# Every third mark without its count, and the sum on ScalarE

### What is the reference?

```python
scores = scale * np.matmul(q, k.transpose(0, 1, 3, 2))      # 2 x 8 heads, 576 x 576, head_dim 64
kth = np.partition(scores, -32, axis=-1)[..., -32:-31]
scores = np.where(scores >= kth, scores, -1000000000.0)
attn = np.exp(scores - np.max(scores, axis=-1, keepdims=True))
attn = attn / (np.sum(attn, axis=-1, keepdims=True) + 1e-09)
attn_out = np.matmul(attn, v)
# x = attn_out, heads side by side: 1152 tokens x 512
# expert = argmax(x @ w_gate), 8 experts, capacity 288
# out = gate * relu(x @ w1[e]) @ w2[e]
```

### Which lines change?

Of the first 60 tiles, every third (the last of its group, 20 in all) is marked without the accumulator. ScalarE copies the marks into a spare bf16 tile with an accumulator output, which becomes the count; it does so nine steps of its loop after it copied that tile's scores. GpSimd's pick waits for the sums, and VectorE waits for a sum before it marks over the same buffer three tiles later.

```diff
+    SUMMED = ALL - 12
+    SUMS_AT = 9
...
+        def is_summed(n):
+
+            return n < SUMMED and n % 3 == 2
+
+        def sums_until(n):
+
+            return sum(1 for k in range(n) if is_summed(k))
...
                 pool.wait_ge(below_ready, TILES * g + tiles.stop)
+                if sums_until(TILES * g + tiles.stop) > 0:
+                    pool.wait_ge(below_summed, sums_until(TILES * g + tiles.stop))
...
+            def sum_below(n):
+                g, t = divmod(n, TILES)
+                act.wait_ge(below_ready, n + 1)
+                if n >= 2 * TILES:
+                    act.wait_ge(picked_ready, check_of(n - 2 * TILES) + 1)
+                nc.scalar.activation(summed[:, :], below[:, n % 3, :], ACT.Copy,
+                                     accum_out=count[:, g % 2, t:t + 1]).then_inc(below_summed, 1)
...
+                if s >= SUMS_AT and is_summed(s - SUMS_AT):
+                    sum_below(s - SUMS_AT)
...
+                    if n >= 3 and is_summed(n - 3):
+                        dve.wait_ge(below_summed, sums_until(n - 2))
+                    if is_summed(n):
+                        nc.vector.tensor_scalar(below[:, j, :], score_tile(n), tops[:, g % 2, t, FIRST - 1:FIRST], None,
+                                                ALU.is_lt).then_inc(below_ready, 1)
+                        continue
                     nc.vector.tensor_scalar(below[:, j, :], score_tile(n), tops[:, g % 2, t, FIRST - 1:FIRST], 0.0,
                                             ALU.is_lt, ALU.add, accum_out=count[:, g % 2, t:t + 1]).then_inc(below_ready, 1)
```

More of the change, by code:

```diff
@@ L101, in routed_topk_attention_moe @@
         rest = sb("rest", [P, 3, S])
+        summed = sb("summed", [P, S], BF16)
         next8 = sb("next8", [P, 2, TILES, 8])
@@ L231, in routed_topk_attention_moe @@
         below_ready = sem("below_ready")
+        below_summed = sem("below_summed")
         rest_ready = sem("rest_ready")
```

### What does the profiler show before the change?

The page is one execution under the profiler, slowest core; times in us unless marked ns, Lnnn a source line. Parts: engine busy times, 40 slices in busy tenths (PEclk is TensorE's granted clock), DMA queues, the critical chain, the costliest instruction groups (busy, mean ns, idle before and its releaser), DMA issues.

```text
span 444.5 us, 8787 instructions
## 1 busy us (share of the span) xinstructions
PE 397.0 (89%) x2813; PEld 345.1 (78%) x2813; DVE 287.5 (65%) x1401; ACT 238.8 (54%) x428; POOL 232.6 (52%) x225
## 2 busy tenths in 40 slices
PE   8867889789798897896989999999999999999993
PEld 7534557567677686786779889969999999999792
DVE  4999998999998999999989956401121212122110
ACT  3534567887888887878798883123121212131320
POOL 4334599789877898899899814402020202020310
PEclk9956659999999999999898999999999999999998
DMA  5330430060140320322100107969999667687400
GB/s 120 79 71 1 125 80 2 3 173 2 39 138 2 79 99 0 122 87 84 27 2 1 28 3 274 392 220 285 379 344 330 233 245 229 237 273 232 174 23 22
DMA packets 56355, 58.46 MB, mean 132 GB/s; under 512 B 37102, under 2 KB 37102, under 8 KB 56304
## 3 DMA queue, kind: packets, MB, share of 16 engines
q1 hardware_dynamic: 52912, 52.81, 37.7%
q0 software_dynamic: 2176, 4.73, 2.8%
q10 hardware_dynamic: 1216, 0.30, 0.3%
HBM read 45.99 MB, written 13.92 MB: 135 GB/s over the span
## 4 chain that ended last, share of the span: by engine, by line
PE 38%; POOL 4%; issue 3%; DVE 2%; ACT 2%; DMA 2%; SPq 0%; POOLq 0%; DVEq 0%; ACTq 0%
PE ps_s L974 14%; PE ps_s L992 11%; PE ps_o L735 4%; PE ps_t L705 2%; PE ps_o L949 2%; POOL probs L531 2%; PE ps_o L926 2%; POOL rest L526 1%; DMA dispatched<-x,r_slot 1%; PE ps_t L902 1%; ACT pT L1081 1%; PE ps_o L914 1%; DMA scores<-dispatched 1%; ACT probs L1063 1%; POOL dispatched L540 1%
## 5 line engine op out<-in xcount | busy, mean ns | idle before, releaser
L526 POOL TENSOR_TENSOR rest<-below,scores 128x576 f32<-128x576 f32 x69 | 96.0, 1408 | 42.1 <-DVE below L1277 42.1
L735 PE MATMUL ps_o<-v_aug,pT 128*128 128x128 f32 (+2 forms) x800 | 102.2, 277 | 0.0
L735 PEld LDWEIGHTS ps_o<-v_aug,pT 128*128 128x128 f32 (+1 forms) x800 | 95.4, 184 | 1.3 <-issue 1.3
L531 POOL TENSOR_TENSOR probs<-scores,probs 128x576 f32<-128x576 f32 x66 | 93.2, 1429 | 0.7 <-ACT probs L1057 0.7
L1178 ACT ACTIVATE scores<-ps_s 128x288 f32<-128x288 f32 x64 | 26.2, 410 | 103.4 <-PE ps_s L974 103.3
L705 PE MATMUL ps_t<-ident,probs 128*128 128x128 f32 x360 | 55.5, 287 | 22.8 <-ACT pT L1081 16.8
L1212 DVE MAX8 cand<-scores 128x8 f32<-128x96 f32 x432 | 72.1, 241 | 2.1 <-ACT scores L1031 2.1
L705 PEld LDWEIGHTS ps_t<-ident,probs 128*128 128x128 f32 x360 | 40.3, 145 | 38.3 <-ACT probs L1063 19.4
L974 PE MATMUL ps_s<-scores 128*128 128x192 f32 (+3 forms) x448 | 66.5, 306 | 0.0
L974 PEld LDWEIGHTS ps_s<-scores 128*128 128x128 f32 x448 | 64.4, 191 | 1.0 <-issue 0.7
L595 POOL DMA_INDIRECT out_dram<-yo,numbers x15 | 13.7, 916 | 95.7 <-DVE yo L1556 76.7
(11 more groups left out here) (166 smaller groups left out, 398.7 us busy)
## 6 DMA issues: line engine op xcount, KB each, us to landing
w_sb<-in_moe_w_dram SPq DMA_DIRECT2D x9, 2048.0 KB, 9.7
scores<-in_moe_w_dram SPq DMA_DIRECT2D x7, 2048.0 KB, 11.3
dispatched<-empty SPq DMA_DIRECT2D x18, 257.0 KB, 3.9
scores<-dispatched SPq DMA_DIRECT2D x21, 192.8 KB, 3.3
out_dram<-empty SPq DMA_DIRECT2D x9, 256.0 KB, 2.6
q_nat<-in_q_dram SPq DMA_DIRECT2D x16, 128.0 KB, 2.3
v_aug<-in_v_dram SPq DMA_DIRECT2D x16, 128.0 KB, 2.4
k_nat<-in_k_dram SPq DMA_DIRECT2D x14, 128.0 KB, 2.4
```

The costliest lines, as they stand in the source:

```text
L526: nc.gpsimd.tensor_tensor(rest[:, n % 3, :], below[:, n % 3, :], score_tile(n), ALU.mult).then_inc(rest_ready, 1)
L531: nc.gpsimd.tensor_tensor(probs[:, n % PROBS, 0:S], score_tile(n), probs[:, n % PROBS, 0:S], ALU.subtract).then_inc(masked_ready, 1)
L735: last = nc.tensor.matmul(dst, lhs, v_aug[:, g % 2, c, h, 0:width], start=(c == 0), stop=(c == TT - 1))
```

### How fast was the old version?

| | before |
|---|---|
| median of 3 runs | 446.08 us (445.88 to 447.22) |
| profiled execution, time / span | 446.2 / 444.5 us |
| busy PE, DVE, ACT, POOL | 397.0, 287.5, 238.8, 232.6 us |
| DVE busy in 60 to 100 / 100 to 140 / 140 to 180 / 180 to 220 us | 38.03 / 38.35 / 39.03 / 39.24 us |
| POOL busy in the same stretches | 34.41 / 35.28 / 33.28 / 34.74 us |
| ACT busy in the same stretches | 32.20 / 32.90 / 33.22 / 31.91 us |

### Faster or slower?

Change in run time: +1.5%.

The changed kernel takes 452.78 us (451.95 to 453.22, 4 runs) against 445.98 us for the kernel before: a ratio of 1.015, with a 95% interval of 1.012 to 1.0181. It is 6.8 us slower. The profiled execution took 453.22 us, with a span of 451.4 us.

What follows compares the result with a forecast made beforehand. The prediction took VectorE to bound the kernel up to about 214 us. Uncounted marks waiting for GpSimd would add 10.6 us at most, about 9 taken, to the time of the kernel before: 454.5 us, range 443.5 to 459.

Steps and rivals of the forecast that it cites:

- VectorE sets the time while the tiles are searched: Up to about 214 us VectorE, busy 38 to 39.6 of every 40 us, bounds the kernel and moves everything behind it.
- the uncounted form runs at two elements a cycle: Uncounted mark on VectorE: 0.51 us for 576 columns, 0.45 us of VectorE; alone that would give back 5.6 us.
- it then waits for a whole GpSimd instruction: Third mark of each group, due at 124.26, waits 0.81 us for GpSimd's first push-down, which ends at 125.07.
- The size per mark: Each uncounted third mark holds VectorE 1.26 us instead of 0.73; over 20 tiles 10.6 us at most, about 9 taken.
- The reason given for taking 9: About 9 us of loss instead of 10.6, since some groups find GpSimd late or idle.
- ScalarE has room for the sums: ScalarE, up to about 214 us, has room for twenty more copies.
- GpSimd absorbs its own delay: GpSimd idles 1.5 us before its group of push-downs, so its own delay is absorbed.
- The rival by which the 5.6 us would come through at 440.5 us: Uncounted marks run at two elements a cycle without waiting for GpSimd, saving 5.6 us; faster overall was given 0.25.

### Why was the prediction right?

The main cause of the 6.8 us is that the uncounted mark and an instruction of GpSimd take turns. The uncounted mark needs something that GpSimd holds while it runs, and the third mark of a group always falls into a push-down that has already begun. It takes 1288 ns on average there. With the same instruction moved to the first place of the group, where GpSimd mostly isn't yet at work, it takes 534 ns and the kernel 442.0 us, against 445.91 for the kernel before, timed beside it. With GpSimd held back until the third mark is done, it takes 594 ns and the kernel 444.28 us. The marks cost VectorE 9.5 us more than counted ones; a wait elsewhere that was 3.1 us shorter hid a part of that.

- That VectorE sets the time while the tiles are searched, so that what it loses moves everything behind it: right. The first mark after the last uncounted one starts at 220.19 us instead of 214.14, the first scatter of tokens at 275.37 instead of 269.34, and the span ends 6.9 us later: 6.05, 6.03 and 6.9 us. The last 0.9 us came behind the scatter, where TensorE was busy for 29.16 us of the next 30.66 instead of 30.09; what it waited for there was not tried.

- That the uncounted form runs at two elements a cycle, about 0.51 us for 576 columns and 0.45 us of VectorE: right. Beside an idle GpSimd it takes 0.52 us, and the next instruction starts 0.43 us after it. From 128 columns (283 ns after the change) to 576 that is 0.53 ns an element, against 1.04 for MAX8. The Trainium skill, in "VectorE: DVE Perf Modes", section "The perf-mode tier table", gives a tensor_scalar on fp32 in SBUF twice the elements per cycle; this trace agrees.

- That it then waits for a whole GpSimd instruction: right, and this was the step on which the forecast stood. The evidence before the change was three two-tensor products on VectorE, 1603 ns each beside GpSimd against 818 ns for a two-tensor instruction without it. The counted mark, in the same overlap, isn't held up: 0.81 us. The Trainium skill, in "SBUF — State Buffer", section "Who interferes with whom", says that a Vector instruction in a two-port mode and GpSimd share a pair of ports, and that the one which starts first has it for its whole instruction. The 13 marks of 1.14 to 1.16 us and the six of 1.59 or 1.60, which differ by when the push-down began, agree.

- The size per mark, 1.26 us of VectorE instead of 0.73: 9.5 us in all measured, against 10.6 forecast as the most and 9 taken. From the start of each to the start of the next instruction (127.46 to 128.55 for one of them), the twenty marks hold VectorE for 24.2 us, 1.21 per mark; the twenty counted ones in their place held it for 14.7 us. That this comes near 9 is in part luck, since two errors cancel. The 13 marks that met a push-down begun 0.57 us earlier hold VectorE for 1.07 us, less than 1.26: the forecast let a mark run its whole 0.45 us after the wait, but it ends 0.32 us after the push-down. The six that met one just begun hold it for 1.52 us. The reason given for taking 9, that some groups would find GpSimd late or idle, is wrong: no group found it idle, and the groups in which it was late, because it picks first, cost the most.

- What the forecast of 454.5 us missed is a wait that shrank. VectorE waits for a small transfer that gathers the flags of failed thresholds. Up to the first mark after the last uncounted one, this wait came to 4.0 us before and to 0.9 us after the change (us in total, times, longest):

```profile
DVE worst L1299 <- DMA bad_row<-bad: 4.0, 3, 1.9
...
DVE worst L1329 <- DMA bad_row<-bad: 0.9, 2, 0.7
```

The first mark of all also came 0.35 us sooner (15.17 us against 15.51). The 9.5 us less 3.1 and 0.35 leave about 6.1, the shift of 6.05 us. The transfer landed 1.9 to 3.7 us after its issue before the change and 1.9 to 2.6 us after it. Why it was late less often was not tried, and one profile of each kernel can't settle it: the wait over the whole run is 4.7 us before, 0.9 after, and 2.4 with every mark counted and the sums kept, while 19 runs of the kernel before spread from 442.07 to 448.16 us. The forecast's own sum is off by a little as well: 446.08 and 9 make 455.1 us, not 454.5, and no reason is given for the difference.

- That ScalarE has room for the sums: right. With every mark counted on VectorE and the twenty sums kept on ScalarE, the kernel took 444.95 us, no slower than before.

- That GpSimd absorbs its own delay: right as far as the rows go. Its push-downs grew by 4.3 us in all, and its idle time in front of them stayed (42.1 and 42.3 us).

- The rival by which the 5.6 us would come through at 440.5 us, the uncounted mark without a wait for GpSimd, didn't happen here but does exist. Put first in its group, the uncounted mark brought 442.0 us against 445.91.

### What carries over to other kernels?

Dropping an accumulator changed here not only the length of a VectorE instruction but also what it waits for: the faster form was held up by GpSimd where the slower one had passed it. Before making such a change, look in the timeline for what GpSimd runs at that moment. If VectorE sets the time, put the fast form where GpSimd waits for it anyway, and the same edit can turn from a loss into a gain, as it did here.

### What did the runs show of the hardware?

- A counted and an uncounted compare of the same 128x576 tile differ in kind. Counted: 798 to 807 ns, whether or not GpSimd runs. Uncounted: 0.49 to 0.52 us alone and up to 1.60 us beside a GpSimd product.
- A held-up VectorE instruction gets its turn between two back-to-back GpSimd instructions: in all twenty groups it ended 0.31 to 0.32 us after the first push-down of the pair, and the pair shown took 3.00 us instead of 2.77. No hold was longer than one GpSimd instruction.
- It goes the other way as well. Where the uncounted mark started 0.16 us ahead of the first instruction of a pick on GpSimd, that one took 0.51 us instead of 0.31.
- The wait isn't shown as a wait. It stands in the instruction's own time, with 0.0 in the idle column, and raises the busy share of the engine: VectorE looked 10.1 us busier with less to do.
- On ScalarE the copy with an accumulator takes 679 ns and its accumulator read, a second instruction, 192 ns (60 to 220 us).
